# Attention and two gated feed-forward layers: v and the output laid out as channels by tokens

### What is the reference?

```python
qn, kn = q / norm(q, over tokens), k / norm(k, over tokens)
a = softmax(kn.T @ qn / tau)            # 256 x 256
x = v @ a                               # 6016 x 256
h = x @ w_in                            # 6016 x 2048
g = P(h) / (Q(h) + 1e-6)                # rational, elementwise
y = g @ w_out                           # 6016 x 256
out = (sigmoid(y @ w_gate) * (y @ w_val)) @ w_out2   # 1536 in the middle
```

### What does the change do?

v is laid out on the host as [16, 128, 2 x 376]: channels on partitions, tokens in a row, one contiguous piece per partition and block. So turn_v is gone with its semaphore, and the split of v reads v_in in SBUF: ScalarE's v_hi waits for the transfer and for the last hidden product of the old block (h_done), VectorE's v_lo for v_hi. Block 1's split moves from slot 7 of step 0 to the head of step 1, as in the other blocks. The next load of v waits for v_lo. In `add_o` w2 is the weights and s moves: two channel halves of three matmuls with 376 columns each, into acc_o, channels by tokens in two banks. One copy and one store per block write the output as [16, 128, 2 x 376], and the host turns it back. The diff, cut to its core:

```diff
-        v_in = region(V_AT, (len(GROUPS), C))
+        v_in = region(V_AT, (CC, TB))
...
-        acc_o = [ps[0:w, 2 + n // 2, n % 2 * C:n % 2 * C + C] for n, (t, w) in enumerate(GROUPS)]
+        acc_o = ps[:, 2:4, 0:TB]
...
-            return first and not is_block(i, 0) and not is_block(i, 1)
+            return first and not is_block(i, 0)
...
             def load_v(i):
-                sp.dma_start(v_in[:, 0:FULL, :], v_full[i, :, :, :]).then_inc(v_loaded, 16)
-                sp.dma_start(v_in[0:REST, FULL, :], v_rest[i, :, :]).then_inc(v_loaded, 16)
+                sp.dma_start(v_in, v_v[i, :, :, :]).then_inc(v_loaded, 16)
...
-                    sp.wait_ge(v_turned, i + 1)
+                    sp.wait_ge(v_lo_ready, i + 1)
                     load_v(i + 1)
                 if tail:
                     sp.wait_ge(o_ready, i + (-1))
-                    sp.dma_start(out_full[i + (-2), :, :, :], o_sb[:, 0:FULL, :]).then_inc(o_stored, 16)
-                    sp.dma_start(out_rest[i + (-2), :, :], o_sb[0:REST, FULL, :]).then_inc(o_stored, 16)
+                    sp.dma_start(out_v[i + (-2), :, :, :], o_sb).then_inc(o_stored, 16)
...
             def split_v(i):
-                act.wait_ge(v_turned, i + 1)
-                nc.scalar.activation(v_hi[:], v_place(i), ACT.Copy).then_inc(v_hi_ready, 1)
+                act.wait_ge(v_loaded, i * 16 + 16)
+                if not is_block(i, 0):
+                    act.wait_ge(h_done, i * PAIRS)
+                nc.scalar.activation(v_hi[:], v_in, ACT.Copy).then_inc(v_hi_ready, 1)
...
-                    if is_block(i, 0) and j == PAIRS - 1:
-                        split_v(1)
...
-                        nc.scalar.activation(o_sb[:, 0:FULL, :], ps[:, 2, :].rearrange("p (a b) -> p a b", a=FULL),
-                                             ACT.Copy)
-                        nc.scalar.activation(o_sb[0:REST, FULL, :], acc_o[FULL], ACT.Copy).then_inc(o_ready, 1)
+                        nc.scalar.activation(o_sb, acc_o, ACT.Copy).then_inc(o_ready, 1)
...
             def split_v(i):
                 dve.wait_ge(v_hi_ready, i + 1)
-                nc.vector.tensor_tensor(v_lo[:], v_place(i), as_f32(v_hi[:]),
+                nc.vector.tensor_tensor(v_lo[:], v_in, as_f32(v_hi[:]),
                                         ALU.subtract).then_inc(v_lo_ready, 1)
...
-            def turn_v(i):
-                pe.wait_ge(v_loaded, i * 32 + 32)
...
-                        last = nc.tensor.transpose(v_place(i)[:, c, t:t + w], v_in[0:w, n, c * P:(c + 1) * P],
-                                                   ident[0:w, 0:w])
-                last.then_inc(v_turned, 1)
...
-                for group, (acc, (t, w)) in enumerate(zip(acc_o, GROUPS)):
-                    l_hi, l_lo = s_hi[n][:, t:t + w], s_lo[n][:, t:t + w]
-
-                    nc.tensor.matmul(acc, l_hi, w2_hi[:, m, :], start=(m == 0 and group % 2 == 0), stop=False)
-                    nc.tensor.matmul(acc, l_hi, w2_lo[:, m, :], start=False, stop=False)
-                    last = nc.tensor.matmul(acc, l_lo, w2_hi[:, m, :], start=False,
-                                            stop=(m == T2 - 1 and (group % 2 == 1 or group == FULL)))
+                for c in range(CC):
+                    l_hi, l_lo = w2_hi[:, m, c * P:(c + 1) * P], w2_lo[:, m, c * P:(c + 1) * P]
+                    nc.tensor.matmul(acc_o[:, c, :], l_hi, s_hi[n], start=(m == 0), stop=False)
+                    nc.tensor.matmul(acc_o[:, c, :], l_hi, s_lo[n], start=False, stop=False)
+                    last = nc.tensor.matmul(acc_o[:, c, :], l_lo, s_hi[n], start=False, stop=(m == T2 - 1))
...
+    arrays["v"] = _np.ascontiguousarray(blocks.transpose(0, 3, 2, 1)).reshape(BLOCKS, P, -1)
```

More of the change, by code:

```diff
@@ L34, in attention_rational_gated_kernel @@
     NT = N // P
-    BLOCKS = 16
     TB = N // BLOCKS
-    GROUPS = [(t, min(P, TB - t)) for t in range(0, TB, P)]
-    FULL, REST = TB // P, TB % P
     PAIRS = T1 // 2
     BANK = 512
-    assert N % P == 0 and N % BLOCKS == 0 and 0 < REST and FULL == 2 and TB <= BANK and CC == 2
+    assert N % P == 0 and N % BLOCKS == 0 and TB % 2 == 0 and TB <= BANK and CC == 2
     LN2 = math.log(2.0)
@@ L124, in attention_rational_gated_kernel @@
         V_AT = 9 * PW
-        v_in = region(V_AT, (len(GROUPS), C))
[L126 to L129, removed]
+        v_in = region(V_AT, (CC, TB))
+        STAGE_AT = V_AT + PW
+        o_sb = region(STAGE_AT, (CC, TB))
+        sg = [region(STAGE_AT + PW + n * TB, (TB,)) for n in range(2)]
+        assert STAGE_AT + 2 * PW <= 10 * KQ_W
         stage = early_stages + [work[:, STAGE_AT + n * W_CHUNK:STAGE_AT + (n + 1) * W_CHUNK] for n in range(2)]
@@ L177, in attention_rational_gated_kernel @@
         w_hi_ready, w_lo_ready = sem("w_hi_ready"), sem("w_lo_ready")
-        v_loaded, v_turned, v_hi_ready, v_lo_ready = (
-            sem("v_loaded"), sem("v_turned"), sem("v_hi_ready"), sem("v_lo_ready"))
+        v_loaded, v_hi_ready, v_lo_ready = sem("v_loaded"), sem("v_hi_ready"), sem("v_lo_ready")
         h_done, h_read, vb_ready = sem("h_done"), sem("h_read"), sem("vb_ready")
@@ L193, in attention_rational_gated_kernel @@
         q_v = q[0].rearrange("(p t) c -> p t c", t=NT)
[L195 to L201, removed]
+        v_v = v.rearrange("b p (a t) -> b p a t", a=CC)
+        out_v = out.rearrange("b p (a t) -> b p a t", a=CC)
         w_in_v = w_in.rearrange("(a p) f -> p a f", p=P)
@@ L238, in is_block @@
             return isinstance(i, int) and i == n
-        def v_place(i):
-            return ps_v1 if is_block(i, 1) else ps_h
         def splits_v(i, first):
-            return first and not is_block(i, 0) and not is_block(i, 1)
+            return first and not is_block(i, 0)
         def steps(eng, step):
@@ L325, in _ @@
             step(BLOCKS + 1, False, False, False, True)
-            sp.wait_ge(o_stored, 32 * BLOCKS + 32)
+            sp.wait_ge(o_stored, 16 * BLOCKS + 16)
         @block.gpsimd
         def _(pool):
-            nc.gpsimd.memset(consts[:, 0:1], SEED_BIAS).then_inc(o_stored, 32)
+            nc.gpsimd.memset(consts[:, 0:1], SEED_BIAS).then_inc(o_stored, 16)
             nc.gpsimd.memset(consts[:, 1:2], -RIPPLE_D)
@@ L482, in step @@
                         act.wait_ge(o_added, i * T2 + (-T2))
-                        act.wait_ge(o_stored, i * 32 + (-32))
-                        nc.scalar.activation(o_sb[:, 0:FULL, :], ps[:, 2, :].rearrange("p (a b) -> p a b", a=FULL),
-                                             ACT.Copy)
-                        nc.scalar.activation(o_sb[0:REST, FULL, :], acc_o[FULL], ACT.Copy).then_inc(o_ready, 1)
+                        act.wait_ge(o_stored, i * 16 + (-16))
+                        nc.scalar.activation(o_sb, acc_o, ACT.Copy).then_inc(o_ready, 1)
                     if isinstance(i, int) and (i, j) in SPLIT:
@@ L700, in _ @@
             pe.wait_ge(ident_ready, 1)
-            turn_v(0)
             for c in range(CC):
@@ L719, in hidden @@
                     pe.wait_ge(v_lo_ready, i + 1)
-                if j > 0 or is_block(i, 1):
+                if j > 0 or not is_block(i, 0):
                     pe.wait_ge(horner2, pair)
@@ L774, in step @@
             def step(i, first, carry, head, tail):
-                if splits_v(i, first):
-                    turn_v(i)
                 for j, now, late, old, gone, early, second, left in slots(i, first, carry, head, tail):
@@ L786, in step @@
                         hidden(i, j, now)
-                    if is_block(i, 0) and j == PAIRS - 1:
-                        turn_v(1)
                     if is_block(i, 0) and M_FIRST + j < len(M_TILES):
@@ L806, in _ @@
             steps(pe, step)
+BLOCKS = 16
 def build(nc, arrays):
@@ L812, in build @@
         args[name] = nc.dram_tensor(f"in_{name}", a.shape, mybir.dt.float32, kind="ExternalInput").ap()
-    out = nc.dram_tensor("out_0", (arrays["q"].shape[1], arrays["moe2_w_out"].shape[1]), mybir.dt.float32,
-                         kind="ExternalOutput").ap()
+    out = nc.dram_tensor("out_0", arrays["v"].shape, mybir.dt.float32, kind="ExternalOutput").ap()
     attention_rational_gated_kernel(
@@ L826 @@
     arrays = {name: _np.ascontiguousarray(a).reshape(_np.shape(a) or (1,)) for name, a in inputs.items()}
+    _, n, c = arrays["v"].shape
+    blocks = arrays["v"].reshape(BLOCKS, n // BLOCKS, c // P, P)
+    arrays["v"] = _np.ascontiguousarray(blocks.transpose(0, 3, 2, 1)).reshape(BLOCKS, P, -1)
     build(nc, arrays)
     r = _run(nc, [{f"in_{name}": a for name, a in arrays.items()}], core_ids=[0])
-    return r.results[0]["out_0"]
+    done = r.results[0]["out_0"].reshape(BLOCKS, P, c // P, n // BLOCKS)
+    return _np.ascontiguousarray(done.transpose(0, 3, 2, 1)).reshape(n, c)
```

1 line of the change is left out of this document (removed).

### What did one profiled run look like?

The page is one execution under the profiler, slowest core; times in us unless marked ns, Lnnn a source line. Parts: engine busy times, 40 slices in busy tenths (PEclk is TensorE's granted clock), DMA queues, the critical chain, the costliest instruction groups (busy, mean ns, idle before and its releaser), DMA issues.

```text
span 1260.9 us, 20950 instructions
## 1 busy us (share of the span) xinstructions
PE 1213.4 (96%) x7438; PEld 1192.9 (95%) x7438; DVE 1085.5 (86%) x1372; ACT 887.9 (70%) x1280; POOL 270.3 (21%) x150
## 2 busy tenths in 40 slices
PE   8778599999999999999999999999999999999998
PEld 6656499999999999999999999999999999999998
DVE  5779898989898898989898898989898898989842
ACT  5677677867777777867777777867777777867732
POOL 1152412212221212212221212212221212212210
PEclk9889899999999999999999999999999999999999
DMA  8830000000000000000000000000000000000000
GB/s 291 300 109 8 5 1 13 14 13 12 0 12 12 12 12 12 12 12 12 0 12 12 12 12 12 12 12 12 0 12 12 12 12 12 12 0 12 0 14 13
DMA packets 23126, 33.84 MB, mean 27 GB/s; under 512 B 2112, under 2 KB 17984, under 8 KB 22848
## 3 DMA queue, kind: packets, MB, share of 16 engines
q1 hardware_dynamic: 22672, 33.56, 7.9%
q10 hardware_dynamic: 432, 0.00, 0.0%
HBM read 27.40 MB, written 6.16 MB: 27 GB/s over the span
## 4 chain that ended last, share of the span: by engine, by line
PE 91%; DVE 5%; ACT 1%; issue 1%; DMA 1%; SPq 0%; ACTq 0%; DVEq 0%
PE ps L656 17%; PE ps L658 17%; PE ps L657 17%; PE ps L738 7%; PE ps L739 7%; PE ps L740 7%; PE ps L765 5%; PE ps L763 5%; PE ps L764 5%; PE ps L689 2%; DMA work<-in_q 1%; DVE work L615 1%; DVE work L605 1%; PE ps L669 1%; DVE work L639 1%
## 5 line engine op out<-in xcount | busy, mean ns | idle before, releaser
L354 POOL TENSOR_TENSOR g_parts<-work,g_parts 128x752 fp32r<-128x752 f32 x128 | 234.4, 1831 | 865.3 <-ACT g_parts L454 865.3
L443 ACT ACTIVATE work<-ps,neg_a 128x752 f32<-128x752 f32 x128 | 125.3, 979 | 154.8 <-PE ps L658 92.2
L656 PE MATMUL ps<-v_hi,m_hi 128*128 128x376 f32 x512 | 175.7, 343 | 29.7 <-DVE work L621 18.6
L658 PE MATMUL ps<-v_hi,m_lo 128*128 128x376 f32 x512 | 174.1, 340 | 0.0
L657 PE MATMUL ps<-v_lo,m_hi 128*128 128x376 f32 x512 | 173.8, 339 | 0.0
L738 PE MATMUL ps<-g_parts,w_hi 128*128 128x376 f32 x512 | 172.7, 337 | 0.0
L739 PE MATMUL ps<-g_parts,w_hi 128*128 128x376 f32 x512 | 170.9, 334 | 0.0
L740 PE MATMUL ps<-g_parts,w_lo 128*128 128x376 f32 x512 | 170.3, 333 | 0.0
L615 DVE TENSOR_TENSOR work<-work,ps 128x752 f32<-128x752 f32 x128 | 119.7, 935 | 49.5 <-ACT work L446 47.1
L765 PE MATMUL ps<-w_hi,ys 128*128 128x256 f32 (+1 forms) x576 | 162.0, 281 | 0.0
L763 PE MATMUL ps<-w_hi,ys 128*128 128x256 f32 (+1 forms) x576 | 161.4, 280 | 0.2 <-DVE ys L588 0.2
(11 more groups left out here) (97 smaller groups left out, 3004.0 us busy)
## 6 DMA issues: line engine op xcount, KB each, us to landing
work<-in_k SPq DMA_DIRECT2D x10, 512.0 KB, 4.7
work<-in_q SPq DMA_DIRECT2D x10, 512.0 KB, 6.1
work<-in_v SPq DMA_DIRECT2D x16, 256.0 KB, 2.8
out<-work SPq DMA_DIRECT2D x16, 256.0 KB, 2.1
before<-in_moe_w_out SPq DMA_DIRECT2D x6, 512.0 KB, 6.1
before<-in_moe_w_in SPq DMA_DIRECT2D x2, 1024.0 KB, 7.4
work<-in_v SPq DMA_DIRECT2D x16, 120.0 KB, 2.7
out<-work SPq DMA_DIRECT2D x16, 120.0 KB, 2.1
```

Source lines behind the costliest of these rows:

```text
L354: nc.gpsimd.tensor_tensor(g_lo[n], g[n], as_f32(g_hi[n]), ALU.subtract).then_inc(g_lo_ready, 1)
L656: nc.tensor.matmul(dst, l_hi, r_hi, start=(n == 0), stop=False)
L658: last = nc.tensor.matmul(dst, l_lo, r_hi, start=False, stop=(n == len(parts) - 1))
```

### What were the times without the change?

| | |
|---|---|
| three runs | 1261.99, 1263.87, 1265.18 us (median 1263.87) |
| span of the profiled execution, first to last instruction | 1260.9 us |
| its own time | not listed apart from the three runs, which lie 1.1 to 4.3 us over the span |
| mean granted TensorE clock | 0.986 |
| matmuls, weight loads | 7438 each |
| instructions of VectorE, ScalarE, GpSimd | 1372, 1280, 150 |

### Did it help?

The kernel now needs 1.2% less time.

The changed kernel takes 1248.25 us (median of 4 runs, 1247.86 to 1250.61) against 1263.28 for the kernel before (4 runs): ratio 0.9881, 95% interval 0.9867 to 0.9895, so 15.0 us or 1.2% faster. Forecast were 1250.1 us, in a range of 1246.5 to 1255. The profiled execution took 1247.94 us with a span of 1246.4, 14.5 us less than the span of before.

The account below looks back on a forecast made before the run. TensorE's stream was taken to set the looped period, 71.00 us becoming 70.0. Terms -5.5, -9.2, -0.4 and +1.3 sum to -13.8: span 1260.9 to 1247.1, plus 3.0 for the median, 1250.1 us, range 1246.5 to 1255.

Parts of the forecast that it names:

- from there TensorE has work to the end: After TensorE's last startup wait, ending at 157.77 us in the kernel before, TensorE was said never to lack work.
- transposes, 14 blocks: Blocks 2 to 15 each lose 0.66 us of TensorE's stream as v's transposes go: 9.2 us less.
- output product, 16 blocks: Per block, 72 matmuls of 376 columns replace 108 of 256, saving 0.35 us: 5.5 us less in all.
- end: At the kernel's end, two copies and two stores become one each: 0.4 us less.
- start: Where blocks 0 and 1 meet, v_lo held by GpSimd delays the hidden product: +1.3 us, bounds 0 and 5.9.
- Rival 3: Output product: a fixed part per matmul makes fewer, longer ones save 9.8 us instead of 5.5: 1245.8 us; chance 6%.
- The split of v: At a looped block's start, v_hi follows the gate copy, v_lo comes some 1.4 us earlier, and neither delays the hidden product.
- The seam: Between blocks 0 and 1, v_lo is held until 136.5, the hidden product starts 5.9 us later, mostly repaid: +1.3 us.
- 1: Rival: the hidden product's delay between blocks 0 and 1 goes through whole: 1254.7 us; chance 10%.
- 2: Rival: in the output product, the wider matmuls save nothing: 1255.6 us; chance 6%.
- 4: Rival: each block's hidden product waits for v_lo or horner2, so the period stays at 71.0: about 1264 us; chance 5%.
- 5: Rival: GpSimd's port lock holds v_lo in every looped block, costing TensorE more than it saves: +8.9, 1272.8 us; chance 3%.

Follow-up runs that it names:

- v alone: Changed kernel with the old output side (s as weights, three token groups, two copies, two stores): 1253.75 us, ratio 0.9929.
- output side alone: Kernel before with only the new output matmuls (w2 as weights), one copy and one store; v still transposed on TensorE: 1258.59 us, ratio 0.9965.
- 752 GpSimd columns: Changed kernel plus one GpSimd operation of 752 columns per looped block, released by v_hi just ahead of v_lo: 1248.02 us, ratio 0.9876.

### Why was the prediction right?

**The bound.** TensorE's stream set the period before and after: 71.00 forecast to become 70.0, measured 70.03, busy throughout. Only "from there TensorE has work to the end" was too strong: from the last looped block's start (1125.74, now 1112.81) to the end it is busy 130.07 of 135.12 us before and 128.72 of 133.55 now, so some 5 us of waits in the tail stayed as they were. Forecast by steps against what the runs gave:

| step | forecast | measured |
|---|---|---|
| transposes, 14 blocks | -9.2 | 0.66 per block (v alone): -9.2 |
| output product, 16 blocks | -5.5 | 0.32 per block (output side alone): -5.1 |
| end | -0.4 | from the last copy's start to the span's end 4.02 before, 3.74 after: -0.3 |
| start | +1.3 | block 2 begins at 202.47, where it was 202.74: -0.3, of which some 0.15 is half of block 0's output product, counted above |
| sum | -13.8 | -14.9, or some -14.7 without what is counted twice; the span fell by 14.5, the median by 15.0 |

The median came out 1.9 us below the forecast: the span was 0.7 us below its 1247.1, and the median lay 1.9 us over the span, not 3.0.

**The output product** was 0.35 by the 0.1714 of other matmuls; its own run at 0.1726, which takes 0.1 us back per block, and the old ones cost 12.74 instead of 12.7. At 0.1726 for 376 columns and 0.118 for 256 the price is 0.46 ns per column in both: what was saved is the 2% of columns. Rival 3's fixed part on top of the columns is in neither price.

**The split of v** did what was said: v_hi behind the gate copy (it starts at 201.24), v_lo 1.9 us ahead of TensorE.

**The seam** is the term with the wrong sign, though the mechanism held. "v_lo is held until 135.7 + 0.8 = 136.5" became 135.00 + 0.80 = 135.80. The term that was mis-sized first is the duration of GpSimd's chunk: I took its 3.03 us from the earlier trace rows, but that operation had itself begun while VectorE was in a two-input operation (L601, 133.41 to 134.35), and 0.7 us of the 3.03 fit that overlap; with VectorE idle at its start it takes 2.34. In every trace here the chunks that begin inside such an operation take 2.98 to 3.14 us, and the one that begins with VectorE idle 2.34: the hold works both ways.

What became of the 5.06 us can be followed from wait to wait of TensorE. The next one ends at 143.75 where it was 142.74, 1.0 us later (1.4 had been worked out): VectorE, the pace here, has lost its own hold of 3.14 us. The hidden product behind it, first in the kernel before, then in the changed one (columns as in the earlier trace rows):

```profile
142.74:146.84 4.10, 4.10 (x13) 4.10 (x14) 2.65 (x3) 1.87 (x2) 1.32 (x1) 0.50 0.00 0
```

```profile
143.75:146.05 2.30, 2.30 (x13) 2.30 (x14) 1.32 (x1) 0.94 (x2) 0.52 (x1) 1.00 0.00 0
```

It ran at a granted clock of 0.50 (1.2 GHz) before and runs at 1.00 (2.4 GHz) now, 1.8 us shorter, and the wait behind it ends at 150.59 where it was 150.63: nothing is left of the delay. The 0.73 us at the last startup wait are made anew, by the clash that the prediction named, VectorE's quad (its "square") against GpSimd's g_lo. Kernel before:

```profile
149.37 1.79 POOL L354 TENSOR_TENSOR g_parts<-work,g_parts 128x752 fp32r<-128x752 f32 x1 [0.72 <-ACT g_parts L454]
150.49 1.46 DVE L639 TENSOR_TENSOR work<-work 128x752 f32<-128x752 f32 x1
```

Changed kernel:

```profile
150.10 1.79 POOL L339 TENSOR_TENSOR g_parts<-work,g_parts 128x752 fp32r<-128x752 f32 x1
150.45 2.23 DVE L620 TENSOR_TENSOR work<-work 128x752 f32<-128x752 f32 x1
```

GpSimd ends 0.73 us later, at 151.89 instead of 151.16, and quad ends 0.79 us behind it in both. The step that was left out is the clock, here and behind the last startup wait. The earlier trace rows showed the first matmuls of both hidden products at 0.68 and 0.65, a low clock; I named that as a bound, and took it as unchanged. In the changed kernel both stretches have the clock at 1.00; the second gives back 1.5 us of TensorE, of which TensorE waited some again. The run with the split back in its old place has the same end without the seam's hold and with the low clock in both, so between the two the seam's cost is nil. That it came out at nothing, and not at the 1.3 forecast, is the luck of where the clock rose.

**Rivals.** 1 fell with the split moved back and with the wait at 158.50. 2 and 3 fell with the output side alone. 4 fell with the period. 5 was made on purpose: the hold exists, 1.2 us of it is free and 2.2 us of it costs 0.46 us per block; GpSimd's rest around v_lo keeps it away. Its forecast had a small slip: 488.42 + 1.82 + 0.80 is 491.04, not 491.2. So had the low end of the range: 1247.1 - 1.3 + 1.1 is 1246.9, not 1246.5.

### What carries over to other kernels?

Where the period of a loop equals one engine's stream at full clock, price a change by start-to-start distances in that stream, count what leaves it, and then look only for the waits that could take its place, with the slack of each read from the timeline. A matmul costs its columns only above a floor (0.112 us here with 128 weight columns). Tiles of 256 moving columns are barely above it; they still went by their columns, so a wider moving operand saved nothing by its width here, only by needing fewer columns in all, while one of 188 or 94 pays for columns that it doesn't have. When six short instructions leave a stream, count the gap behind them too. When an operand moves from PSUM to SBUF, look for GpSimd beside it: alone the operation took as long as before (0.93 to 0.94 us), and beside a GpSimd operation it ended 0.80 us after that one.

### What did the runs show of the hardware that I had not expected?

- The floor: 0.1117 us at 188 columns, 0.1118 at 94, and 0.110 for the old transposes once the gap behind them is counted. I had expected 0.095, from 0.57 / 6.
- The hold between VectorE and GpSimd goes both ways: the same GpSimd operation takes 3.03 us in the earlier trace rows and 2.34 when VectorE is idle at its start, and v_lo, caught by GpSimd, ends 0.80 us after it, for 1.88, 2.34 and 2.85 us of GpSimd.
- In a start where TensorE waits for another engine, reaching a stage earlier can buy little: behind the last startup wait the hidden product ran at a granted clock of 0.50 after 5.53 us of idling and took about twice as long, and at 1.00 after 1.95 us.
- The start differs by up to 2.7 us between executions of the same code up to there (last startup wait at 158.50 in the changed kernel, at 161.21 with 752 GpSimd columns, which differs from it in steps 2 to 15 only), with v_lo of block 0 at 57.37 and 59.95. All of it lies ahead of the wait near 121 us (120.94 and 123.66). That is as much as the runs scatter, and why the periods, not the medians, carry the small terms.
